# Moving the reciprocal of the softmax and splitting the lowering of weight pieces anew in a top-k attention with two feed-forward nets

### Which function is being tuned?

```python
def _attn_ref(q, k, v):                      # q, k, v: [4, 8, 576, 64]
    scores = (1.0 / np.sqrt(D)) * np.matmul(q, k.transpose(0, 1, 3, 2))
    kth = np.partition(scores, -32, axis=-1)[..., -32:-31]
    scores = np.where(scores >= kth, scores, -1000000000.0)
    scores = scores - np.max(scores, axis=-1, keepdims=True)
    attn = np.exp(scores)
    attn = attn / (np.sum(attn, axis=-1, keepdims=True) + 1e-09)
    return np.matmul(attn, v)

def _moe_ref(x, w_in, w_out):                # x: [2304, 512], w_in: [512, 2048]
    h = x @ w_in
    g = h * (1.0 / (1.0 + np.exp(-1.702 * h)))
    return g @ w_out

def _moe2_ref(x, w1, w2, w3, w_out):         # w1, w2: [512, 1024], w3: [1024, 1024]
    h = (x @ w1) * (x @ w2) @ w3
    return h @ w_out                         # w_out: [1024, 512]
```

### What does the change do?

- The reciprocal of a tile's sum and the high part of its probabilities move one slot later (three slots behind the tile's own instead of two), and the reciprocal moves ahead in VectorE's slot. GpSimd's low part stays in its slot but goes last among the tile's steps there; the sending of probabilities, the product with v and all units of the nets move one slot later. The ring of score rows has 6 places instead of 5, and the ring of second weights 5 instead of 6.
- Stored pieces: ScalarE scales one half of the piece in place, GpSimd the other half, and GpSimd subtracts the high part from all of it; VectorE does nothing. Pieces of w_in and w_out: VectorE still lowers a quarter, ScalarE and GpSimd scale 3/8 each, and GpSimd subtracts in the remaining three quarters. GpSimd does the piece ahead of its work on the sum and the probabilities. Pieces from number 12 on are split one slot later.

```diff
--- before.py
+++ after.py
@@ -36,7 +36,8 @@
 NU = 16
 KD = DM // P
 WBLK = FF2 // P
-RING = 5
+RING = 6
+W_RING = 5
 FF_RING = 6
 BANKS = 4
 
@@ -50,7 +51,7 @@
 BEHIND = {"in": 0, "out": 0, "a": 1, "b": 1, "y": 2}
 LAST_PART = {"in": 0, "a": 0, "b": 0, "out": 3, "y": 1}
 SECOND = 2 * WBLK + 2 * KD
-FIRST_UNIT_SLOT = 4
+FIRST_UNIT_SLOT = 5
 UNITS_IN_SLOT = (3, 4, 3, 4, 2, 4, 3, 4, 2, 3, 4, 3, 3, 2, 4, 3, 3, 2)
 
 
@@ -114,9 +115,9 @@
 W_OUT_LOAD_SLOTS = {22: 0, 23: 1, 24: 2, 25: 3}
 W_OUT_SUM_SLOTS = {28: 0, 30: 1, 32: 2, 34: 3}
 W_OUT_SCALE_SLOT = 36
-SPLIT_SLOTS = {first + i: number + i for first, number, n in ((18, 0, 8), (26, 8, 4), (31, 12, 8), (40, 20, 8))
+SPLIT_SLOTS = {first + i: number + i for first, number, n in ((18, 0, 8), (26, 8, 4), (32, 12, 8), (41, 20, 8))
                for i in range(n)}
-FIRST_LOAD_SLOT = 44
+FIRST_LOAD_SLOT = 45
 PIECES = 8
 PIECE = KD * FF1 // PIECES
 STORED = 12
@@ -181,7 +182,7 @@
 def weighed_in(slot):
 
 
-    t = Tile(slot - 4)
+    t = Tile(slot - 5)
     return t if t.exists() and t.ends_pair() else None
 
 
@@ -293,7 +294,7 @@
     th = sb("tanh", [P, FF_RING, CHUNK], FP32)
     gf = sb("gate", [P, FF_RING, CHUNK], FP32)
     x2s = sb("x2_out", [P, KD, CHUNK], FP32)
-    wr = sb("w_ring", [P, 6, 2, KD, P], FP16)
+    wr = sb("w_ring", [P, W_RING, 2, KD, P], FP16)
     x2p = [sb(f"x2_{part}", [P, KD, CHUNK], FP16) for part in ("high", "low")]
     stage = sb("piece", [P, 2, PIECE], FP32)
     split = sb("piece_split", [P, 2, 2, 2, KD, P], FP16)
@@ -344,8 +345,8 @@
     w_out_magnitudes = sb("w_out_magnitudes", [P, 4, DM], BF16, at=pinned["w_ring"])
 
     split_more = sb("piece_split_more", [P, 2, 2, 2, KD, P], FP16, at=pinned["w_ring"] + 4 * DM * 2)
-    assert pinned["piece_split_more"] + 2 * 4 * KD * P * 2 <= pinned["x2_high"]
-    assert pinned["w_ring"] + KD * FF2 * 4 <= pinned["piece"]
+    assert pinned["piece_split_more"] + 2 * 4 * KD * P * 2 <= pinned["x2_low"]
+    assert pinned["w_ring"] + KD * FF2 * 4 <= pinned["piece_split"]
 
     ps = nc.alloc_psum_tensor("scores_ps", [P, 2, 512], FP32)
     xq = nc.alloc_psum_tensor("x_T_ps", [P, 512], FP32)
@@ -366,7 +367,7 @@
     w_in_scaled, ab_scaled = sem("w_in_scaled"), sem("ab_scaled")
     piece_loaded, piece_high = [sem("piece_loaded0"), sem("piece_loaded1")], sem("piece_high")
     piece_low = [sem("piece_low0"), sem("piece_low1")]
-    piece_scaled, piece_stored = sem("piece_scaled"), [sem(f"piece_stored{i}") for i in range(4)]
+    piece_scaled, piece_stored = [sem("piece_scaled0"), sem("piece_scaled1")], [sem(f"piece_stored{i}") for i in range(4)]
     ident_set, zeros_set = sem("ident_set"), sem("zeros_set")
     qk_done, s_copied = sem("qk_done"), sem("s_copied")
     search_a, search_b, recip_done = sem("search_a"), sem("search_b"), sem("recip_done")
@@ -384,7 +385,7 @@
     x2_bounded, x2_downed, x2_scaled, y_scaled = (sem("x2_bounded"), sem("x2_downed"), sem("x2_scaled"),
                                                   sem("y_scaled"))
     x2_high, x2_low = sem("x2_high"), sem("x2_low")
-    w2_loaded = [sem(f"w2_loaded{i}") for i in range(6)]
+    w2_loaded = [sem(f"w2_loaded{i}") for i in range(W_RING)]
     y_copied, y_stored = sem("y_copied"), [sem(f"y_stored{i}") for i in range(KD)]
 
 
@@ -438,17 +439,21 @@
             return flat
         return flat.rearrange("p (u k j) -> p u k j" if which == 5 else "p (k u j) -> p u k j", u=2, k=KD)
 
-    def early(a, i):
-
-        if i < STORED:
-            return a[:, :, 0, :]
-        return a[:, 0:PIECE // KD]
-
-    def late(a, i):
-
-        if i < STORED:
-            return a[:, :, 1:KD, :]
-        return a[:, PIECE // KD:PIECE]
+    def lowered_by_vector(a):
+
+        return a[:, 0:PIECE // 4]
+
+    def scaled_by_scalar(a, i):
+
+        return a[:, :, 0:KD // 2, :] if i < STORED else a[:, PIECE // 4:5 * PIECE // 8]
+
+    def scaled_by_gpsimd(a, i):
+
+        return a[:, :, KD // 2:KD, :] if i < STORED else a[:, 5 * PIECE // 8:PIECE]
+
+    def lowered_by_gpsimd(a, i):
+
+        return [a[:, u, :, :] for u in range(2)] if i < STORED else [a[:, PIECE // 4:PIECE]]
 
     def pieces_lowered(n):
 
@@ -543,6 +548,8 @@
             def load_piece(i):
 
                 wait(sp, piece_low[i % 2], pieces_lowered(i // 2))
+                if i == 0:
+                    sp.wait_ge(magnitudes_set, 8)
                 dst = stage[:, i % 2, :]
                 which, j = piece_of(i)
                 if which == 1:
@@ -570,16 +577,18 @@
                     sp.dma_start(wx_d[number, :, :], split_place(i)[:, u, :, :, :].rearrange("p a k j -> p (a k j)")
                                  ).then_inc(piece_stored[i % 4], 16)
 
-            def load_second(number):
-
-                spot = number % 6
-                sp.dma_start(wr[:, spot, :, :, :].rearrange("p a k j -> p (a k j)"), wx_d[number, :, :]
+            def load_second(n):
+
+                spot = n % W_RING
+                sp.dma_start(wr[:, spot, :, :, :].rearrange("p a k j -> p (a k j)"), wx_d[n % SECOND, :, :]
                              ).then_inc(w2_loaded[spot], 16)
 
             def load_ahead(u):
 
-                sp.wait_ge(second_done, SECOND * u.c + u.number + 1)
-                load_second((u.number + 6) % SECOND)
+                n = SECOND * u.c + u.number
+                if n + W_RING < SECOND * NCHUNK:
+                    sp.wait_ge(second_done, n + 1)
+                    load_second(n + W_RING)
 
             def store_y(u):
 
@@ -604,7 +613,7 @@
                 if slot == 0:
                     start_loads()
                 for u in units_in(slot - 1):
-                    if u.second and not (u.c == NCHUNK - 1 and u.number + 6 >= SECOND):
+                    if u.second:
                         load_ahead(u)
                 if slot in W_IN_LOADS:
                     load_w_in(W_IN_LOADS[slot])
@@ -613,7 +622,7 @@
                     see_second(1, 2 * half, 2 * half + 2)
                 if slot in SPLIT_SLOTS:
                     load_piece(SPLIT_SLOTS[slot])
-                send_probs(Tile(slot - 3))
+                send_probs(Tile(slot - 4))
                 if slot - 1 in PRODUCT_COPIES:
                     store_w3o(PRODUCT_COPIES[slot - 1])
                 if slot - 2 in SPLIT_SLOTS and SPLIT_SLOTS[slot - 2] < STORED:
@@ -624,8 +633,8 @@
                     sp.wait_ge(w_out_summed, 4)
                     for stored in piece_stored:
                         sp.wait_ge(stored, 2 * 16 * 3)
-                    for number in range(6):
-                        load_second(number)
+                    for n in range(W_RING):
+                        load_second(n)
                 if slot in V_LOADS:
                     load_v(V_LOADS[slot])
                 ahead, s = slot // CT + 1, slot % CT
@@ -786,8 +795,9 @@
                     operands = [([w[:, m, u.i * P:(u.i + 1) * P] for w in w_out], [g[:, m, :] for g in gt])
                                 for m in range(4 * u.part, 4 * u.part + 4)]
                 else:
-                    spot = u.number % 6
-                    pe.wait_ge(w2_loaded[spot], 16 * (SECOND // 6 * c + u.number // 6 + 1))
+                    n = SECOND * c + u.number
+                    spot = n % W_RING
+                    pe.wait_ge(w2_loaded[spot], 16 * (n // W_RING + 1))
                     if u.kind == "y":
                         if u.i == 0:
                             pe.wait_ge(ab_low, WBLK * c + 4 * u.part + 4)
@@ -959,6 +969,9 @@
             def high_x2(c):
 
                 act.wait_ge(x2_scaled, c + 1)
+                if c == 0:
+                    for stored in piece_stored:
+                        act.wait_ge(stored, 2 * 16 * 3)
 
                 wait(act, second_done, SECOND * (c - 1) + 2 * WBLK)
                 act.activation(x2p[0][:, :, :], x2s[:, :, :], ACT.Copy, scale=x2_scale[:, 0:1]).then_inc(x2_high, 1)
@@ -979,6 +992,9 @@
 
                     wait(act, piece_stored[i % 4], 2 * 16 * (i // 4))
                 act.activation(piece_place(i, 0), piece_source(i), ACT.Copy, scale=piece_scale(i)).then_inc(piece_high, 1)
+                act.wait_ge(piece_high, i + 1)
+                part = scaled_by_scalar(piece_source(i), i)
+                act.activation(part, part, ACT.Copy, scale=piece_scale(i)).then_inc(piece_scaled[0], 1)
 
             def sum_w_out(i):
 
@@ -1034,8 +1050,8 @@
                 if ready is not None:
                     high_xt(ready)
                 for b, j in V_SUMS.get(slot, ()):
-                    sum_v(b, j, Tile(slot - 2))
-                high_probs(Tile(slot - 2))
+                    sum_v(b, j, Tile(slot - 3))
+                high_probs(Tile(slot - 3))
                 high_for = period_at(slot, X2_SPREAD + 1)
                 if high_for is not None:
                     high_x2(high_for)
@@ -1258,10 +1274,12 @@
 
             def low_piece(i):
 
+                if i < STORED:
+                    return
                 dve.wait_ge(piece_high, i + 1)
```

(25 more changed lines are left out.)

### What did one profiled run look like?

The page is one execution under the profiler, slowest core; times in us unless marked ns, Lnnn a source line. Parts: engine busy times, 40 slices in busy tenths (PEclk is TensorE's granted clock), DMA queues, the critical chain, the costliest instruction groups (busy, mean ns, idle before and its releaser), DMA issues.

```text
span 1067.4 us, 21906 instructions
## 1 busy us (share of the span) xinstructions
PE 952.6 (89%) x7672; PEld 650.8 (61%) x7676; DVE 876.0 (82%) x1972; ACT 714.4 (67%) x1462; POOL 589.8 (55%) x826
## 2 busy tenths in 40 slices
PE   4668878787668999999899989999999999999998
PEld 1223345454445666776667767676677667787776
DVE  5688899999989999998999999989999999331020
ACT  3587776796877677777776678768876687442122
POOL 1354377777798555655775556546765566422111
PEclk9888988999889999999999999999999999999999
DMA  9963589977455654785467557763666357623364
GB/s 318 325 176 69 123 232 300 279 180 173 101 159 131 155 125 107 202 183 114 96 145 172 105 107 185 194 132 86 148 146 149 86 116 143 136 77 86 90 176 135
DMA packets 252174, 164.50 MB, mean 154 GB/s; under 512 B 196000, under 2 KB 208288, under 8 KB 251552
## 3 DMA queue, kind: packets, MB, share of 16 engines
q1 hardware_dynamic: 252064, 163.10, 62.5%
HBM read 102.76 MB, written 13.11 MB: 109 GB/s over the span
## 4 chain that ended last, share of the span: by engine, by line
PE 53%; DVE 14%; ACT 10%; issue 9%; POOL 8%; DMA 5%; SPq 1%; POOLq 0%; ACTq 0%; DVEq 0%
PE ff_ps L737 42%; PE x_T_ps L691 4%; PE scores_ps L672 4%; DVE search L1097 2%; DVE top L1094 2%; DVE search L1103 2%; DVE top L1086 2%; DMA w_T<-w_T_in 2%; DMA probs_T<-prob_rows 2%; POOL g_low L1378 1%; ACT prob_rows L890 1%; ACT scores L862 1%; DMA piece<-w 1%; POOL prob_rows L1356 1%; POOL scores L1354 1%
## 5 line engine op out<-in xcount | busy, mean ns | idle before, releaser
L737 PE MATMUL ff_ps<-x_high,w_ring 128*128 128x288 f16 x1024 | 199.0, 286 | 1.5 <-ACT x_out L917 1.1
L1356 POOL TENSOR_TENSOR prob_rows<-scores,prob_rows 128x576 f16<-128x576 f32 x144 | 184.8, 1283 | 12.0
L890 ACT ACTIVATE prob_rows<-scores,inverse_total 128x576 f16<-128x576 f32 x144 | 111.0, 771 | 58.3 <-DVE inverse_total L1114 47.6
L842 ACT ACTIVATE scores<-scores_ps 128x576 f32<-128x576 f32 x144 | 92.4, 642 | 81.0 <-POOL prob_rows L1356 54.5
L737 PE MATMUL ff_ps<-x_low,w_ring 128*128 128x288 f16 x512 | 146.4, 286 | 0.0
L737 PE MATMUL ff_ps<-x_T_high,w_in_high 128*128 128x288 f16 x448 | 131.5, 294 | 15.1 <-DVE gate L1127 10.9
L672 PE MATMUL scores_ps<-keys,queries 64*64 64x288 f32 (+1 forms) x1280 | 107.0, 442 | 38.5 <-ACT scores L842 29.9
L737 PE MATMUL ff_ps<-x_T_low,w_in_high 128*128 128x288 f16 x448 | 131.2, 293 | 0.0
L737 PE MATMUL ff_ps<-x_T_high,w_in_low 128*128 128x288 f16 x448 | 131.2, 293 | 0.0
L737 PE MATMUL ff_ps<-g_high,w_out_high 128*128 128x288 f16 x448 | 128.5, 287 | 0.0
L1378 POOL TENSOR_TENSOR ab_low<-gate,ab_high 128x288 f16<-128x288 f32 x64 | 46.9, 734 | 147.2 <-ACT ab_high L957 147.1
(11 more groups left out here) (120 smaller groups left out, 2176.7 us busy)
## 6 DMA issues: line engine op xcount, KB each, us to landing
w_ring<-second_weights SPq DMA_DIRECT2D x192, 256.0 KB, 3.0
queries<-q_T SPq DMA_DIRECT2D x32, 288.0 KB, 4.4
keys<-k_T SPq DMA_DIRECT2D x8, 576.0 KB, 6.4
out<-y_out SPq DMA_DIRECT2D x32, 144.0 KB, 2.4
w_T<-w_T_in SPq DMA_DIRECT2D x2, 2048.0 KB, 17.2
v_rows<-v_rows_in SPq DMA_DIRECT2D x4, 1024.0 KB, 6.7
w_in_whole<-w_in SPq DMA_DIRECT2D x4, 1024.0 KB, 16.4
piece<-w SPq DMA_DIRECT2D x8, 512.0 KB, 5.4
```

Source lines behind the costliest of these rows:

```text
L737: last = nc.tensor.matmul(out, stationary[i], moving[j], start=first and n == 0, stop=last_one and n == 2)
L842: act.activation(sc[:, t.ring(RING), :].rearrange("p (a b) -> p a b", a=2), ps[:, :, 0:HALF], ACT.Copy).then_inc(s_copied, 1)
L890: act.activation(rows[:, rows_place(t), 0, 0:S], sc[:, t.ring(RING), :], ACT.Copy, scale=rinv[:, r:r + 1]).then_inc(prob_high, 1)
L1356: pool.tensor_tensor(rows[:, rows_place(t), 1, 0:S], row, rows[:, rows_place(t), 0, 0:S], ALU.subtract).then_inc(prob_low, 1)
```

### How fast was the old version?

| | |
|---|---|
| median of 3 runs | 1067.9 us (1065.34 to 1068.33) |
| profiled execution | 1069.15 us, its span 1067.4 us |
| mean granted TensorE clock | 0.968 |
| TensorE busy | 952.6 us, 89% of the span |
| VectorE busy | 876.0 us, 82% |
| ScalarE busy | 714.4 us, 67% |
| GpSimd busy | 589.8 us, 55% |
| chain that ended last | PE 53%, DVE 14%, ACT 10%, issue 9%, POOL 8%, DMA 5% |

### Did it help?

The edit cost 3.0% of the run time.

The changed kernel takes 1098.9 us (median of 4 runs, 1096.2 to 1102.9) where the kernel before takes 1067.9 us (median of 3; a fourth execution of it took 2840.1 us and is left out): a ratio of 1.030, 95% interval 1.0254 to 1.0346. It is slower by 31.0 us. The profiled execution took 1102.9 us, its span is 1101.1 us.

What follows compares the result with a forecast made beforehand. VectorE and TensorE were taken to bound the body almost alike, TensorE alone the end. Terms: -9 - 7 - 5 + 4.6 + 2 = -14.4 us, so 1067.9 becomes 1053.5 us, between 1041 and 1067 us.

Steps and rivals of the forecast that it cites:

- three waits: VectorE's 42.3 us for GpSimd's sum, ScalarE's 47.6 us behind the reciprocal, ScalarE's 54.5 us for a free score row: go or nearly go.
- The body: From 400 to 900 us: shorter waits gain 9 us, as TensorE has only 18.7 us idle left.
- The early part: Before 400 us, VectorE has 25 us idle: 7 us credited for the later reciprocal, and 5 us for the stored pieces.
- The price of 13.3 us for VectorE's part: Twelve stored pieces lose VectorE's work, 6 x 1.08 + 6 x 1.14 us; only 5 us credited, as slots also wait for other engines.
- The 2 us for collisions: Added work of ScalarE and GpSimd collides with other work: 2 us more.
- The tail: Feed-forward units move one slot back, so a slot's worth, 37 matmuls of 972 in 120 us, lands there: +4.6 us.
- The ring of second weights: The w ring with five places should cost about nothing.
- The way to the other side: TensorE and VectorE already full, sum waits shift to gates, tail paid, longer GpSimd steps hold rows: 1073 us; slower 0.14.

### Why was the prediction wrong?

**The main cause.** The kernel became 31 us slower, 1098.9 us against 1067.9 us, because two engines wait for each other in a loop from slot to slot. The prediction credited 9 us less for the body and had no term for this loop; that is the step that failed. The reciprocal and the high part of the probabilities went one slot later, but the low part on GpSimd stayed in its slot, and so moved from the slot after the high part into the same one. GpSimd then waits in nearly every slot (131 of 144) for ScalarE's high part, 205.1 us in all, and everything behind it in its queue is late with it: the gates, and the bias, an instruction of 0.29 us without which ScalarE's next exponential can't start. ScalarE waited 11.9 us for this bias before the change and 204.2 us after it. From tile 54, which lies behind the splitting of the weight pieces, to the last one, 143, it took 576.3 us instead of 538.7 us, 6.48 us a tile instead of 6.05 us (first search pass to first search pass). With the next bias put ahead of the low part and the gates on GpSimd, and nothing else altered, the changed kernel took 1043.4 us instead of 1098.9 us and the wait was 1.6 us; with the low part a slot later it took 1058.4 us. Both are faster than the kernel before at 1068.2 us, so undoing the loop takes back the whole loss and more. (The kernel before took 1067.9 us beside the changed one and 1068.2 us beside these two.) The Trainium skill states, in "PSUM — Partial Sum Buffer", section "Engine vs sequencer instructions", that the queues of ScalarE, VectorE and GpSimd are strictly first in, first out. The trace agrees: the input of one bias was ready at 571.55 us, and it ran at 575.99 us, behind the low part and two gates.

**Which waits go.** The prediction said that three waits would go or nearly go. Two did: ScalarE's 47.6 us for the reciprocal and its 54.5 us for a free row left the list. VectorE's 42.3 us for GpSimd's sum was only halved, to 22.0 us; from 400 to 900 us it had been 13.9 us and went. What the prediction left out was to go through the order of each engine's slot after the shift and ask which producer now runs in the same slot as its consumer. It only looked at the edges that the change relaxes, not at the one that it tightens.

**The body, forecast at 9 us less from 400 to 900 us.** This is the step that failed: between tiles 54 and 143 it was 37.6 us more, and from 400 to 900 us TensorE was busy 458.4 us instead of 481.3 us. ScalarE's 204.2 us for the bias came in the place of the waits that were taken away. Whether the shift alone is worth 9 us isn't shown. With the low part a slot later these tiles took 543.8 us, 5.1 us more than in the kernel before, and all that this kernel gains over it lies ahead of tile 54 (19.0 us); with the bias ahead of the low part they took 528.1 us, 10.6 us less, but there ScalarE's wait for the bias is also shorter than in the kernel before (1.6 against 11.9 us).

**The early part, forecast at 7 us less for the reciprocal and 5 us less for the pieces.** At tile 54 the changed kernel was 10.7 us ahead, close to the 12 us, but that was luck: neither share came about as forecast. The 7 us was to come from VectorE's idle time spread over the first 400 us. Instead 7.0 us were gained at one place, ahead of tile 7, where VectorE had stood 7.6 us in front of one reciprocal. And the loop cost time here too: ScalarE waited 37.4 us for the bias in the first 370 us (4.2 us before the change), and with the bias ahead of the low part tile 54 started 9.5 us sooner (348.9 instead of 358.4 us), with the low part a slot later 8.3 us sooner. So a larger gain, some 20 us against the kernel before, was in part eaten up by a loss, and neither was in the sum.

The pieces gave nothing in either kernel in which their split was varied: with their old split put back, the changed kernel reaches tile 54 after 357.2 instead of 358.4 us and takes 1098.1 us; and the new split alone in the kernel before gives 1072.1 us, 4 us more, for which no cause is shown. There VectorE's work from 50 to 400 us fell by 16.1 us and its wait for GpSimd's sum in the same stretch rose by 14.0 us. The price of 13.3 us for VectorE's part was read rightly as busy time, but VectorE waits for another engine in those slots, and less work became more waiting. What the new split is worth once the loop is undone wasn't tested. The 2 us for collisions of ScalarE's and GpSimd's added work can't be told from nothing either.

**The tail, forecast at 4.6 us more.** The units of one slot did move behind the last search: from the first pass of the last tile to the end it was 6.8 us more (166.4 against 159.6 us). In the kernels with the low part a slot later and with the bias ahead it was 4.8 and 4.9 us more, so the mechanism and its size held; the other 2 us were there only together with the loop.

**The ring of second weights, forecast at nothing.** It has five places in the kernel that takes 1043.4 us too, and TensorE's idle time there in front of the 1024 matmuls of one large group that reads the ring is 0.4 us in all; it wasn't varied by itself. The ring of six score rows wasn't either.

**The way to the other side, forecast at 1073 us.** The prediction's own counter-argument was that the waits for the sum only shift to the gates and the longer GpSimd steps hold up the rows. It had the direction, but not the mechanism. VectorE's wait in front of a gate for ScalarE's tanh did rise, from 25.4 to 64.5 us, but it was 27.3 us with the bias ahead of the low part, so it came with the loop; and no wait for a free row is left in the changed kernel.

**What stays open.** Why the low part a slot later is 15 us slower than the bias ahead (1058.4 against 1043.4 us) is only argued. The wait for the bias is 20.4 us against 1.6 us and that for free rows 47.6 us against 27.6 us; which of them makes the difference wasn't separated. The loop was undone in two ways, both by the order on GpSimd; that a round of it is longer than a slot of the other engines is read from the timeline.

### What carries over to other kernels?

When one stage of a software pipeline is moved a slot, write down for every engine the order of its slot and check each pair of producer and consumer for how many slots lie between them now; a pair that fell from one slot to none makes everything behind the consumer in its queue wait, and that costs time where something short and urgent stands there. Put a small instruction that another engine's next step needs ahead of any instruction that waits for that engine in the same slot; here the place of one 0.29 us instruction in GpSimd's order was worth 55 us (1098.9 against 1043.4 us). And before crediting work taken off a busy engine, look at what it waits for in those slots: 16 us less work on VectorE came back as 14 us more waiting.

### What did the runs show of the hardware?

VectorE's low part of a quarter of a piece (256 columns, two inputs from SBUF) took 459 to 1573 ns for the same shape. A long one at 206 us in the kernel before, GpSimd's subtraction beside it, and a short one at 199 us:

```profile
206.18 1.57 DVE L1262 SCALAR_TENSOR_TENSOR piece_split_more<-piece,scale,piece_split_more 128x256 f16<-128x256 f32 x1
```

```profile
205.83 1.64 POOL L1386 TENSOR_TENSOR piece_split_more<-piece,piece_split_more 128x768 f16<-128x768 f32 x1
```

```profile
199.35 0.46 DVE L1262 SCALAR_TENSOR_TENSOR piece_split<-piece,scale,piece_split 128x256 f16<-128x256 f32 x1
```

GpSimd's subtraction ran from 205.83 to 207.47; VectorE's instruction counted as busy from 206.18 and ended at 207.75, 0.28 us behind it. At 199.35 us, where GpSimd's subtraction had ended 0.3 us before, the same instruction took 0.46 us. The Trainium skill says, in "SBUF — State Buffer", section "SBUF: two separate sides", that VectorE and GpSimd share a port pair which one of them holds for a whole instruction while the other blocks, among others when a VectorE instruction with two SBUF inputs meets a GpSimd one that reads SBUF; the trace agrees, in that VectorE's instruction ended behind GpSimd's and GpSimd's, which had started first, kept its 1.64 us. Why it ended only 0.28 us behind, and not the 0.46 us that it takes alone, isn't shown. So one busy time of 1.57 us on VectorE holds 1.1 us that no view lists as a wait.
